# Two feed-forward layers after a causal convolution: full 128-row matrix passes against pairs of 64-row passes

## The diff under test

Every matmul and transpose of the new kernel uses 64 rows of the matrix unit, and they come in pairs: one on rows 0 to 63, one on rows 64 to 127, each into a PSUM bank of its own. Hidden tiles j and j+8 are worked together: the up-projection takes 9 such pairs (3 blocks of 64 input rows, 3 products each, one half of the unit for each of the two tiles), and the down-projections of the two tiles take 10 pairs, with each half summing its own 64 hidden rows into a bank of its own. ACT and DVE work on 128x1024 operands (two banks) where they worked on 128x512. The input parts are stored in both halves of the partitions, for which DVE makes three copies per segment (`x_spread`). At a segment's end two pairs of output banks are summed (`fold`), and there is one set of output banks instead of two alternating ones: the next segment's first down-projection waits for `y_free`. The weights' low parts are made by one subtraction on DVE, POOL makes none, and weights are loaded through two buffers that take turns. The order of ups, downs and transposes is in `steps_of`.

```diff
+    def steps_of(s):
+        turn = [("turn", s)] if NEXT_X[s] is not None or Y_OUT[s] is not None else []
+        early, late = ([], turn) if s in LATE_TURNS else (turn, [])
+        before = [[("down", -2)], [("down", -1)]] if s else [[], []]
+        return ([("up", 0)] + before[0] + [("up", 1)] + before[1] + [("up", 2), ("up", 3), ("down", 0)] + early
+                + [("down", 1), ("up", 4), ("down", 2), ("up", 5), ("down", 3), ("up", 6), ("down", 4)] + late
+                + [("up", 7), ("down", 5)])
...
-        WI = [sb(f"w_in_parts{l}", [P, 2, 2, F], fp32r) for l in range(2)]
+        WI = [sb(f"w_in_parts{l}", [P, 3, 2, PR * P], fp32r) for l in range(2)]
         WO = [sb(f"w_out_parts{l}", [P, FT, 2 * D], fp32r) for l in range(2)]
-        raw_in = sb("raw_w_in", [P, 2, F])
-        raw_out = sb("raw_w_out", [P, FT, D])
...
+        X = [sb(f"x_parts{i}", [P, 3, 2, NC], fp32r) for i in range(2)]
+        gate = [sb(f"g{i}", [P, 2, NC]) for i in range(2)]
+        GH = [sb(f"g_hi{i}", [P, 2, NC], fp32r) for i in range(4)]
+        GL = [sb(f"g_lo{i}", [P, 2, NC], fp32r) for i in range(4)]
...
+        hb = [pb(f"h_pair{i}", [P, 2, NC]) for i in range(2)]
+        ym = [pb(f"y_main_psum{i}", [P, NC]) for i in range(2)]
+        yr = [pb(f"y_rest_psum{i}", [P, NC]) for i in range(2)]
...
-            for l in range(2):
-                for q in range(PIECES):
-                    a, b = q * TP * P, (q + 1) * TP * P
-                    done = 2 * (PIECES * l + q)
-                    pool.wait_ge(w_hi_done, done + 1)
-                    pool.tensor_tensor(raw_in[:, :, a:b], raw_in[:, :, a:b],
-                                       WI[l][:, :, 0, a:b].bitcast(fp32), ALU.subtract).then_inc(w_rest_done, 1)
-                    pool.wait_ge(w_hi_done, done + 2)
-                    r = raw_out[:, q * TP:(q + 1) * TP, :]
-                    pool.tensor_tensor(r, r, WO[l][:, q * TP:(q + 1) * TP, 0:D].bitcast(fp32),
-                                       ALU.subtract).then_inc(w_rest_done, 1)
...
+            def fold(s):
+                act.wait_ge(down_done, (s + 1) * PR)
+                act.activation(fold_main[:, :], ym[0][:, :], ACT.Copy).then_inc(half_out, 1)
+                act.activation(fold_rest[:, :], yr[0][:, :], ACT.Copy).then_inc(half_out, 1)
...
+            def in_lo(q):
+                dve.wait_ge(in_hi_done, q + 1)
+                c = (q % PIECES) * CP
+                parts = WI[q // PIECES]
+                dve.tensor_tensor(parts[:, :, 1, c:c + CP], raw_in[q % 2][:, :, :], parts[:, :, 0, c:c + CP].bitcast(fp32),
+                                  ALU.subtract).then_inc(in_lo_done, 1)
+            def out_lo(q):
+                dve.wait_ge(out_hi_done, q + 1)
+                j = (q % PIECES) * JP
+                parts = WO[q // PIECES][:, :, :].rearrange("p (a j) d -> p a j d", a=2)[:, :, j:j + JP, :]
+                raw = raw_out[q % 2]
+                dve.tensor_tensor(parts[:, :, :, D:2 * P], raw[:, :, :, P:D], parts[:, :, :, P:D].bitcast(fp32), ALU.subtract)
+                dve.tensor_tensor(parts[:, :, :, 2 * P:2 * D], raw[:, :, :, 0:P], parts[:, :, :, 0:P].bitcast(fp32),
+                                  ALU.subtract).then_inc(out_lo_done, 1)
...
+            def x_spread(s, turned):
+                x = X[s % 2]
+                dve.wait_ge(x_lo_done, 2 * s + 1)
+                dve.tensor_copy(x[HP:P, 1, :, :], x[0:HP, 0, :, :])
+                dve.tensor_copy(x[0:HP, 1, :, :], x[HP:P, 0, :, :])
+                dve.wait_ge(x_lo_done, 2 * s + 2)
+                if turned is not None:
+                    dve.wait_ge(turned_taken, turned + 1)
+                dve.tensor_copy(x[HP:P, 2, :, :], x[0:HP, 2, :, :]).then_inc(x_ready, 1)
+            def fold(s):
+                dve.wait_ge(half_out, s * 2 + 1)
+                if s + 2 <= SEGS:
+                    dve.wait_ge(x_ready, min(s + 2, SEGS))
+                if LAYER[s] == 0:
+                    dve.tensor_tensor(stage[:, :], ym[1][:, :], fold_main[:, :], ALU.add)
...
+                dve.wait_ge(half_out, s * 2 + 2)
+                upper = fold_rest[REST:P, :]
+                dve.tensor_tensor(fold_sum[:, :], yr[1][0:REST, :], fold_rest[0:REST, :], ALU.add).then_inc(y_summed, 1)
+                dve.tensor_tensor(upper, yr[1][REST:P, :], upper, ALU.add).then_inc(y_free, 1)
+                dve.wait_ge(y_summed, s + 1)
...
+            conv_ops(0, range(SOFT + 4))
+            in_lo(0)
+            conv_ops(0, range(SOFT + 4, SOFT + 7))
+            out_lo(0)
+            conv_ops(0, range(SOFT + 7, SOFT + 10))
+            in_lo(1)
+            conv_ops(0, range(SOFT + 10, CONV))
...
+                h = hb[PAIR[key]]
                 for t in range(TPC):
-                    pe.transpose(tm[:, t * P:(t + 1) * P], conv[:, t, 0:P], ident[:, :])
+                    for i, r in enumerate(ROWS):
+                        pe.transpose(h[:, i, t * HP:(t + 1) * HP], conv[r, t, 0:P], ident[r, :])
                 for t in range(TPC // 2):
-                    last = pe.transpose(tr[:, t * P:(t + 1) * P],
-                                        conv_rest[:, t, :, :].rearrange("p h d -> p (h d)"), ident[:, :])
+                    for i, r in enumerate(ROWS):
+                        last = pe.transpose(h[:, i, QC + t * HP:QC + (t + 1) * HP],
+                                            conv_rest[r, t, :, :].rearrange("p h d -> p (h d)"), ident[r, :])
...
-            def up(layer, par, f):
-                a, b = f * P, (f + 1) * P
-                w, h = WI[layer], hp[f % 2]
-                pe.matmul(h[:, :], w[:, 0, 0, a:b], XH[par][:, :], start=True, stop=False)
-                pe.matmul(h[:, :], w[:, 0, 0, a:b], XL[par][:, :], start=False, stop=False)
-                pe.matmul(h[:, :], w[:, 0, 1, a:b], XH[par][:, :], start=False, stop=False)
-                pe.matmul(h[:, :], w[:, 1, 0, a:b], XR[par][:, :], start=False, stop=False)
-                pe.matmul(h[:, :], w[:, 1, 1, a:b], XR[par][:, :], start=False, stop=True).then_inc(h_ready, 1)
...
+            def up(s, j):
+                n = s * PR + j
+                if j == 0:
+                    pe.wait_ge(x_ready, s + 1)
+                if s in (0, 2) and j % JP == 0:
+                    pe.wait_ge(in_lo_done, LAYER[s] * PIECES + j // JP + 1)
+                pair_free(("up", n))
+                w, v, h = WI[LAYER[s]], X[s % 2], hb[PAIR[("up", n)]]
+                c = slice(j * P, (j + 1) * P)
+                for slot in range(3):
+                    for a, b in ((0, 0), (0, 1), (1, 0)):
+                        first, end = (slot, a, b) == (0, 0, 0), (slot, a, b) == (2, 1, 0)
+                        for i, r in enumerate(ROWS):
+                            last = pe.matmul(h[:, i, :], w[r, slot, a, c], v[r, slot, b, :], start=first, stop=end)
+                last.then_inc(h_ready, 1)
+            def down(s, j):
+                n = s * PR + j
+                if j == 0 and s:
+                    pe.wait_ge(y_free, s)
+                if s in (0, 2) and j % JP == 0:
+                    pe.wait_ge(out_lo_done, LAYER[s] * PIECES + j // JP + 1)
+                gh, gl = GH[n % 4], GL[n % 4]
+                first, end = j == 0, j == PR - 1
+                for i in range(2):
+                    w = WO[LAYER[s]][:, j + i * PR, :]
+                    def main(rows, part, g, start, stop):
+                        r = ROWS[rows]
+                        c = slice(0, P) if part == 0 else slice(2 * P, 2 * D)
+                        return pe.matmul(ym[rows][:, :], w[r, c], g[r, i, :], start=start, stop=stop)
+                    def rest(rows, g, start, stop):
+                        r = ROWS[rows]
+                        return pe.matmul(yr[rows][:, :], w[r, P:2 * P], g[r, i, :], start=start, stop=stop)
+                    begin, finish = first and i == 0, end and i == 1
+                    for rows in range(2):
+                        main(rows, 1, gh, begin, False)
+                    for rows in range(2):
+                        rest(rows, gh, begin, False)
+                    for rows in range(2):
+                        main(rows, 0, gh, False, False)
+                    for rows in range(2):
+                        main(rows, 0, gl, False, finish)
+                    for rows in range(2):
+                        last = rest(rows, gl, False, finish)
+                last.then_inc(down_done, 1)
```

More of the change, by code:

```diff
@@ L35, in conv_two_ffn_kernel @@
     P = 128
+    HP = P // 2
     REST = D - P
@@ L55, in conv_two_ffn_kernel @@
     out_rows = out.rearrange("(p t) d -> p (t d)", t=TPP)
+    LAYER = [0, 0] + [1 - s % 2 for s in range(2, SEGS)]
+    LAYER[SEGS - 2:] = [1, 1]
+    CHUNK = []
+    for s in range(SEGS):
+        CHUNK.append(LAYER[:s].count(LAYER[s]))
+    assert LAYER.count(0) == NCH and LAYER.count(1) == NCH
+    STEPS = SEGS * PR
+    NEXT_X = [CHUNK[s + 1] if s + 1 < SEGS and LAYER[s + 1] == 0 else None for s in range(SEGS)]
```

(146 more changed lines are left out.)

506 lines of the change are left out of this document (212 added, 294 removed).

## The program it belongs to

```
def _attn_ref(x, weight_gen):                       # x (2, 4096, 192), weight_gen (2, 4096, 8, 7)
    w = np.exp(weight_gen - np.max(weight_gen, axis=-1, keepdims=True))
    w = w / (np.sum(w, axis=-1, keepdims=True) + 1e-09)
    x_pad = np.concatenate([zeros(B, 6, D), x], axis=1)
    out[b, s, h, g] = sum over k of w[b, s, h, k] * x_pad[b, s + k, h, g]      # 8 heads of 24

def _moe_ref(x, w_in, w_out):                       # w_in (192, 2048), w_out (2048, 192)
    h = x @ w_in
    g = np.maximum(0.01 * h, h)
    return g @ w_out

def _moe2_ref(x, w_in, w_out):
    h = x @ w_in
    r = np.maximum(h, 0.0)
    return (r * r) @ w_out

def reference(...):
    return _moe2_ref(_moe_ref(_attn_ref(x, weight_gen).reshape(8192, 192), ...), ...)
```

## Baseline

| what | value |
|---|---|
| time, median of 3 | 1267.99 us (1266.48 to 1268.75) |
| profiled execution, time and span | 1268.28 us, 1266.5 us |
| PE busy (matmuls) | 1218.3 us, 96% |
| PEld busy (weight loads, beside the matmuls) | 986.9 us, 78% |
| DVE busy | 828.3 us, 65% |
| ACT busy | 709.4 us, 56% |
| POOL busy | 45.4 us, 4% |
| granted TensorE clock, mean | 0.998 of full |
| chain that ended last | PE 95%, DVE 4%, DMA 1% |

### One profiled run, no edit

The page is one execution under the profiler, slowest core; times in us unless marked ns, Lnnn a source line. Parts: engine busy times, 40 slices in busy tenths (PEclk is TensorE's granted clock), DMA queues, the critical chain, the costliest instruction groups (busy, mean ns, idle before and its releaser), DMA issues.

```text
span 1266.5 us, 13669 instructions
## 1 busy us (share of the span) xinstructions
PE 1218.3 (96%) x5312; PEld 986.9 (78%) x5312; DVE 828.3 (65%) x1216; ACT 709.4 (56%) x1257; POOL 45.4 (4%) x26
## 2 busy tenths in 40 slices
PE   0789999999999999999999999999999999999998
PEld 0668888888888888888888888888888888888886
DVE  7775866657576674856657576665857657574565
ACT  3656555555555555555555555555555655555554
POOL 6240000000000000000000000000000000000000
PEclk9999999999999999999999999999999999999999
DMA  7500100001010010100001010010101001000000
GB/s 185 151 0 1 35 12 11 26 13 35 13 35 1 13 36 13 35 13 31 5 13 36 13 35 1 13 35 13 35 13 35 1 13 35 13 1 1 13 1 25
DMA packets 13921, 32.06 MB, mean 25 GB/s; under 512 B 1316, under 2 KB 7586, under 8 KB 13856
## 3 DMA queue, kind: packets, MB, share of 16 engines
q1 hardware_dynamic: 13856, 31.19, 7.7%
HBM read 24.89 MB, written 6.29 MB: 25 GB/s over the span
## 4 chain that ended last, share of the span: by engine, by line
PE 95%; DVE 4%; DMA 1%; ACT 0%; issue 0%; SPq 0%; DVEq 0%
PE y_main_psum L615 9%; PE y_rest_psum L616 9%; PE y_rest_psum L612 9%; PE y_main_psum L611 9%; PE y_main_psum L613 9%; PE h_psum L601 9%; PE h_psum L599 9%; PE h_psum L600 9%; PE h_psum L603 9%; PE h_psum L602 9%; DVE conv_out L472 2%; DVE tap_product L467 1%; PE h_psum L626 1%; DMA x_window<-in_x_dram 1%; DVE g_lo L548 1%; PE h_psum L627 1%
## 5 line engine op out<-in xcount | busy, mean ns | idle before, releaser
L548 DVE TENSOR_TENSOR g_lo<-g,g_hi 128x512 fp32r<-128x512 f32 x512 | 360.4, 704 | 344.2 <-ACT g L368 271.0
L367 ACT ACTIVATE g_hi<-h_psum 128x512 fp32r<-128x512 f32 x256 | 153.2, 598 | 259.5 <-PE h_psum L603 242.0
L399 ACT ACTIVATE g_hi<-g 128x512 fp32r<-128x512 f32 x256 | 161.9, 632 | 157.3 <-DVE g L529 153.6
L529 DVE SCALAR_TENSOR_TENSOR g<-h_psum,act_u 128x512 f32<-128x512 f32 x256 | 177.1, 692 | 72.6 <-ACT act_u L370 68.0
L370 ACT ACTIVATE act_u<-h_psum 128x512 f32<-128x512 f32 x256 | 153.3, 599 | 106.6 <-PE h_psum L603 86.9
L615 PE MATMUL y_main_psum<-g_lo,w_out_parts 128*128 128x512 f32 x512 | 202.5, 396 | 4.3 <-DVE g_lo L548 4.3
L612 PE MATMUL y_rest_psum<-g_hi,w_out_parts 128*128 128x512 f32 x512 | 202.4, 395 | 0.0
L611 PE MATMUL y_main_psum<-g_hi,w_out_parts 128*128 128x512 f32 x512 | 202.3, 395 | 0.0
L613 PE MATMUL y_main_psum<-g_hi,w_out_parts 128*128 128x512 f32 x512 | 202.3, 395 | 0.0
L616 PE MATMUL y_rest_psum<-g_lo,w_out_parts 128*128 128x512 f32 x512 | 201.9, 394 | 0.0
L599 PE MATMUL h_psum<-x_hi,w_in_parts 128*128 128x512 f32 x480 | 192.6, 401 | 0.0
(11 more groups left out here) (67 smaller groups left out, 1020.9 us busy)
## 6 DMA issues: line engine op xcount, KB each, us to landing
x_window<-in_x_dram SPq DMA_DIRECT2D x14, 960.0 KB, 4.6
out_dram<-raw_w_in SPq DMA_DIRECT2D x16, 384.0 KB, 2.4
raw_w_out<-in_moe_w_out_dram SPq DMA_DIRECT2D x8, 384.0 KB, 7.6
raw_w_in<-in_moe_w_in_dram SPq DMA_DIRECT2D x8, 256.0 KB, 5.4
raw_w_in<-in_moe_w_in_dram SPq DMA_DIRECT2D x16, 128.0 KB, 6.0
tap_logits<-in_weight_gen_dram SPq DMA_DIRECT2D x16, 112.0 KB, 4.6
x_window<-in_x_dram SPq DMA_DIRECT2D x1, 768.0 KB
x_window<-in_x_dram SPq DMA_DIRECT2D x2, 283.5 KB
```

The lines of the kernel that those rows point to most:

```text
L529: dve.scalar_tensor_tensor(gate[f % 2][:, :], hp[f % 2][:, :], 0.0, act_u[f % 2][:, :], ALU.max, ALU.mult).then_inc(g_ready, 1)
L548: dve.tensor_tensor(GL[f % 4][:, :], gate[f % 2][:, :], GH[f % 4][:, :].bitcast(fp32), ALU.subtract).then_inc(glo_ready, 1)
```

## Forecast, written ahead of the run

TensorE was taken as the bound, busy 96% of the span. From 1268 us, 60 us for passes and 8 us for the start were subtracted and 14 us of waits added: 1214 us, range 1190 to 1275.

## Timing with the edit

Faster: a run takes 3.5% less time than it did.

The changed kernel takes 1222.84 us (median of 4 runs, 1221.37 to 1224.35), the kernel before 1267.67 us: ratio 0.9647, 95% interval 0.963 to 0.9663, or 45 us less. The profiled execution has a span of 1221.2 us at a mean granted clock of 0.995.

The account below looks back on a forecast made before the run.

Parts of the forecast that it names:

- 60 us from the passes: TensorE's up-projections: one pass in twenty goes, 4864 pairs take 1133 us instead of 1193, 60 us less, all on the path.
- 8 us from an earlier start: Before the first transposes: DVE saves about 14 us without POOL's work, its added work takes back about 6.
- 14 us of new waits: TensorE waiting for DVE work in front of emptying the output banks: 14 us in all for waits of this kind.
- two halves cost one pass: Paired 64-row passes on TensorE: both halves run beside each other at the cost of one full pass, 0.233 us.
- The rival that their weight loads would queue: TensorE's half-row weight loads don't overlap, 0.29 us for two: about 1490 us; rarer, within the 0.21 chance of slower.
- a price of POOL's work beside them: DVE's first convolution: eleven operations take 2.2 to 2.4 us instead of 0.96 while POOL makes low parts.
- The rival that was ranked first: DVE late at most of 31 segment boundaries, 3 us each: 93 us instead of 14, about 1293 us; chance of slower 0.21.
- The estimate of 3.3 us for the emptying: Output banks at segment ends: two ACT copies and three DVE operations need 3.3 us of the 4.2 us available.
- the suspicion that DVE's added work shows: At the output banks: any DVE work before their emptying shows as a wait; DVE, 65% busy, gets more work.

## Afterwards

### Why the prediction was right, and where its sum was off

The prediction was 1214 us, within 1190 to 1275, and faster; measured were 1222.8. Its sum was 60 us from the passes, 8 us from an earlier start, and 14 us of new waits.

**The main cause.** Two things made the kernel 45 us faster, and a third took back part of it. The up-projections take 9 pairs of half passes for two tiles instead of 10 full passes, and a pair costs TensorE the 0.233 us of a full pass, since the two halves load and multiply side by side. This is worth 256 x 0.233 = 60 us on paper; with a tenth pair put back the kernel took 1274.5 us, 51.7 more, with 6 us less of waits for the gate. And the weights' low parts no longer run on POOL beside DVE's convolution: done alone in the kernel before, this took it from 1267.7 to 1247.6 us. Against them stands the half-row form itself: at 20 pairs its 1274.5 us are 26.9 more than the 1247.6 of the full rows at 20 passes. These three are steps from one measured kernel to the next, -20.1 + 26.9 - 51.7 = -44.9 us. At 19 passes the half-row form costs 31 us: a full-row kernel with low parts on DVE and one product left out took 1191.7 us.

**The passes.** That two halves cost one pass was assumed and held. The rival that their weight loads would queue (1490 us) fell: the two loads of a pair lie in the same 0.19 us. The Trainium skill ("TensorE: Matmul & The Clock Gate", The mechanism) says that matmuls on different row groups run at the same time; the trace agrees, with 0.233 us for a pair as for one pass. It also says there that matmuls start and end strictly in program order. With the halves of an up issued one after the other, a run shows matmuls of the following down starting before the up's last ones; that form took 1352.9 us, 130 more, where strict order would have cost several hundred. Here the measurement decides.

**The start.** The prediction read DVE's 768-element operations of 2.2 to 2.4 us, against 0.96 us for one of them, as a price of POOL's work beside them. This was right: with the low parts on DVE in the kernel before they take 0.95 us, and in the changed kernel the first transposes start at 23.2 us instead of 37.0. The 2.2 and 2.4 us are means, though: eight of the eleven ran beside POOL and took 2.5 to 3.1 us each, and three took 0.95 us before POOL began; the sum is the same. The first up starts at 29.1 us instead of 39.3, 10 us earlier where 8 were forecast. Of the two engines' contention the Trainium skill ("SBUF — State Buffer", Who interferes with whom) says that a two-input DVE operation with both inputs in SBUF contends with the reads of POOL. The traces agree, and show the size: while POOL subtracts, DVE makes one operation to each of POOL's and ends it 0.8 us after POOL's. So eight subtractions of 2.5 to 3.1 us made eight operations of DVE that long in the kernel before. Later in that kernel, DVE's subtractions for the gate's low part took 2.3 us beside POOL instead of 0.7. With the subtractions put back on POOL in the changed kernel, four of 1.4 to 2.5 us fell beside the convolution, and the kernel took 1228.8 us, only 5.9 more.

**The waits, the mis-sized term.** 60 and 10 us gained and 45 seen leave 25 us where the prediction had 14. The 14 us were a guess at waits behind DVE, with the output banks as their likeliest place; waits behind DVE came, but at other places, so that the term was right in kind and not in place or size. The 25 us are made of four things.

- In 13 chunks TensorE waits twice for DVE's gate in the second layer's segment, 0.64 and 0.43 us as idle time. Read from start to start it is more: the transposes start 1.03 us after the last pair before them and the next up 0.85 us, where a pair takes 0.23, so 1.42 us a chunk and 18 us in all. The cause is DVE, late behind the fold (the summing of the output banks) and the last convolution operations. With three of these moved into the first layer's segment the waits before the transposes went, those before the next up stayed, and the kernel took 1211.6 us; with the transposes moved instead, 1223.8, for the wait only changed its place.
- The first ups of segments 1 and 3 wait 3.1 and 4.7 us for copies of the input in the other half of the partitions. The ups behind them take 3.8 us instead of 2.36, at a granted clock of 0.91 over 20 us around them, where the engine had idled just before. With the copies one step earlier the waits shrank by 5.2 us, the ups were back at 2.36, and the kernel took 1213.6 us. The kernel before had 5.4 us of waits in its first segments, which went.
- The end is longer: from the start of the last pass to the last instruction 8.8 us (1212.44 to 1221.2) instead of 6.2 (1260.28 to 1266.5), for the last transposes wait 3.8 us behind the fold.
- Against them, the transposes became cheaper, which the prediction had left out: the transposes of one chunk's input or output, twelve half-row ones in six pairs, cost 0.42 us of TensorE where six full ones cost 0.66, 8 us over 32 such groups.

These come to 18 + 8 + 3 - 5 + 3 - 8 = 19 us of the 25; about 6 us are not assigned to a place.

**The rival that was ranked first.** The prediction named the one set of output banks, emptied within two ups, as the strongest way to a slower kernel (1293 us). It doesn't bind: the freeing addition ended 1.26 us before the down that needs it. With that down placed one up earlier the wait appeared at once, 0.84 us at each of 30 boundaries, and the kernel took 1241.1 us. The estimate of 3.3 us for the emptying was a little high (558.97 to 561.71, 2.7 us), and right was the suspicion that DVE's added work shows, but it showed at the next use of the gate and not at the banks.

**What was possible.** With the three convolution operations and the copies of the input both moved, the kernel took 1202.7 us, 20 us under the changed kernel and 65 under the kernel before. So DVE's order of work gives back 20 of the 31 us that the half-row form costs; 11 remain.

### What to carry to other kernels

Where an engine is busy 95% of the span, count what each part of a change does alone: the place of some subtractions in the first 80 us brought 20 us in the kernel before, without the new matmul form. What a part is worth depends on the kernel around it: undone in the changed kernel, the same part cost 6 us. When a second engine is made fuller with longer steps, write down its order of work around each hand-over and move what nobody waits for (here the end of the next convolution) away from it; moving the waiter instead gained nothing. A pair of half-row matmuls is worth its trouble where it saves passes, not by itself: with as many pairs as passes it took 1274.5 us against 1247.6.

### What the runs showed of the hardware that was not expected

- Matmuls on the two halves of the rows needn't alternate in the issue order: nine and nine cost 0.51 us more per up-projection than alternating, not 2.1, and matmuls of one half started before earlier issued ones of the other.
- A wait of TensorE costs more than its idle time in the profile: 1.07 us a chunk as idle, 1.42 us from start to start. A matmul's recorded 0.40 us outlast the 0.233 us to the next start by 0.17, and idle time is counted from the recorded end; two waits a chunk make 0.34 us.
- Waits of 3.1 and 4.7 us were followed by an up at 3.8 us instead of 2.36, with the granted clock at 0.91 over 20 us; when they had shrunk to 1.5 and 1.1 us, the ups took 2.36 us. The slow up doesn't follow such a wait each time: behind the same wait of 3.1 us it took 4.2 us with the three convolution operations moved (clock 0.83 over the 20 us), and 2.35 us with the segment's first down-projection one up earlier (clock 1.00).
- A two-input DVE operation of 768 elements took 0.95 us alone, and beside POOL about as long as POOL's own subtraction: 2.5 to 3.1 us in one kernel, 1.5 to 2.6 us in another with smaller subtractions, one operation of DVE to one of POOL.
